# Attention, gated product and routed experts in one kernel: keys of nine tiles moved ahead, first counts in halves, a new split of the products, four banks for the first expert

**Profiler page.** One profiled execution on the slowest core, in us unless ns is written; L12 is line 12 of the kernel. 1 busy time (PEld: TensorE's weight loads), 2 busy tenths in 40 slices (PEclk: granted clock), 3 DMA queues, 4 the chain that ended last, 5 costly groups with the idle time before them and its releaser, 6 DMA issues.

```text
span 605.7 us, 13230 instructions
## 1 busy us (share of the span) xinstructions
PE 591.8 (98%) x4696; PEld 504.7 (83%) x4696; DVE 416.3 (69%) x1326; ACT 289.5 (48%) x692; POOL 321.7 (53%) x279
## 2 busy tenths in 40 slices
PE   8999999999999999999999999999999999999995
PEld 6777778999999899899878877777778889888893
DVE  4777751232256439989889998889857767767670
ACT  5999983333333332422413224243436765667640
POOL 8677753455456455545447561000088686667741
PEclk9999999999999999999999999999999999999998
DMA  7424292555654473464113151412569767886400
GB/s 245 154 92 148 87 325 68 122 108 107 184 166 139 144 197 114 140 173 143 36 48 146 54 193 40 154 53 71 225 220 384 250 237 235 304 284 237 162 27 27
DMA packets 98112, 94.52 MB, mean 156 GB/s; under 512 B 26440, under 2 KB 75880, under 8 KB 97408
## 3 DMA queue, kind: packets, MB, share of 16 engines
q1 hardware_dynamic: 95712, 86.97, 46.1%
q0 software_dynamic: 2048, 6.29, 3.2%
q10 hardware_dynamic: 288, 0.41, 0.2%
HBM read 87.27 MB, written 6.39 MB: 155 GB/s over the span
## 4 chain that ended last, share of the span: by engine, by line
PE 78%; DVE 15%; ACT 3%; issue 3%; POOL 0%; ACTq 0%; DVEq 0%; POOLq 0%
PE bank L1422 12%; PE bank L1303 11%; PE bank L1305 11%; PE bank L1304 11%; PE bank L1519 8%; PE bank L1542 5%; PE bank L1521 4%; PE bank L1243 3%; PE bank L1294 3%; PE bank L1227 3%; DVE ge L957 2%; DVE ge L959 2%; PE bank L1316 2%; ACT pe_sb L706 2%; DVE ge L975 1%
## 5 line engine op out<-in xcount | busy, mean ns | idle before, releaser
L563 POOL TENSOR_TENSOR wl_ab<-raw_ab,wh_ab 128x1024 fp32r<-128x1024 f32 x46 | 110.2, 2396 | 106.3 <-ACT wh_ab L678 106.3
L1303 PE MATMUL bank<-xh,wh_ab 128*128 128x384 f32 x384 | 130.3, 339 | 1.2 <-DVE hid L1003 1.2
L1305 PE MATMUL bank<-xh,wl_ab 128*128 128x384 f32 x384 | 128.5, 335 | 0.0
L1304 PE MATMUL bank<-xl,wh_ab 128*128 128x384 f32 x384 | 128.4, 334 | 0.0
L678 ACT ACTIVATE wh_ab<-raw_ab 128x1024 fp32r<-128x1024 f32 x46 | 48.8, 1061 | 137.1 <-PE bank L1305 124.7
L634 POOL TENSOR_TENSOR w2l<-w_raw,w2h 128x1024 fp32r<-128x1024 f32 x32 | 75.7, 2391 | 34.5 <-DVE w1l L1112 34.3
L1003 DVE TENSOR_TENSOR hid<-hid,bank 128x384 f32<-128x384 f32 x48 | 26.5, 553 | 80.9 <-ACT hid L694 80.9
L1303 PEld LDWEIGHTS bank<-xh,wh_ab 128*128 128x128 f32 x384 | 72.0, 188 | 7.6 <-issue 7.0
L1519 PE MATMUL bank<-xg,w1h 128*128 128x384 f32 x256 | 73.4, 359 | 0.2 <-DVE xg L1141 0.2
L1304 PEld LDWEIGHTS bank<-xl,wh_ab 128*128 128x128 f32 x384 | 72.1, 188 | 0.0
L1305 PEld LDWEIGHTS bank<-xh,wl_ab 128*128 128x128 f32 x384 | 72.1, 188 | 0.0
(11 more groups left out here) (163 smaller groups left out, 1205.6 us busy)
## 6 DMA issues: line engine op xcount, KB each, us to landing
w_sb<-in_moe_w_dram SPq DMA_DIRECT2D x8, 2048.0 KB, 8.2
w_raw<-in_moe_w_dram SPq DMA_DIRECT2D x32, 512.0 KB, 7.9
raw_ab<-in_moe_w_a_dram SPq DMA_DIRECT2D x48, 256.0 KB, 3.2
raw_ab<-in_moe_w_b_dram SPq DMA_DIRECT2D x48, 256.0 KB, 3.6
raw_out<-in_moe_w_out_dram SPq DMA_DIRECT2D x24, 256.0 KB, 2.6
lb<-logit_rows SPq DMA_DIRECT2D x4, 1536.0 KB, 6.5
v_sb<-in_v_dram SPq DMA_DIRECT2D x8, 384.0 KB
woT<-in_moe_w_outT_dram SPq DMA_DIRECT2D x1, 3072.0 KB, 11.4
```

The costliest lines, as they stand in the source:

```text
L563: pool.tensor_tensor(wl_ab[s % 2][:, :], raw_ab[s % 3][:, :], wh_ab[s % 2][:, :].bitcast(F32), ALU.subtract).then_inc(abl_done, 1)
L1303: pe.matmul(dst, lh, rh, start=first, stop=False)
L1304: pe.matmul(dst, lh, rl, start=False, stop=False)
L1305: return pe.matmul(dst, ll, rh, start=False, stop=last)
```

**Starting point.**

| what | us |
|---|---|
| time, median of 3 runs | 608.34 (608.21 to 609.28) |
| profiled execution | 607.39 |
| its span in the profile | 605.7 |
| TensorE busy | 591.8 (98%) |
| VectorE busy | 416.3 (69%) |
| ScalarE busy | 289.5 (48%) |
| GpSimd busy | 321.7 (53%) |

**Reference program.**

```python
# 1: attention, B=2, H=8, S=768, D=64; key kept if pos < 4 or 0 <= q - k < 128
a = softmax(mask(q @ k.T / 8)); x = (a @ v)            # -> x [1536, 512]
# 2: gated product, 512 -> 1536 -> 512
y = ((x @ w_a) * (x @ w_b)) @ w_out                    # -> y [1536, 512]
# 3: routed experts, E = 8, F = 1024, cap = 1536 // 8 = 192
logits = y @ w_gate                                    # [1536, 8]
order = np.argsort(-logits.flatten())
for idx in order:
    tok, e = idx // E, idx % E
    if assigned[tok] >= 0 or counts[e] >= cap: continue
    assigned[tok] = e; counts[e] += 1
for e in range(E):
    mask = assigned == e
    out[mask] = np.maximum(y[mask] @ w1[e], 0) @ w2[e]
```

**Modification.** The keys of the tiles are worked out in three parts (tiles 0 to 2 in the gated stage, 3 to 8 just before the last chunk's logits are copied, 9 to 11 behind the comparisons), and the first choice, which needs keys alone, stands ahead of the last group count. The comparison with earlier chunks and that with the own chunk are issued apart, the own ones of the first three groups later. The search has steps of 192, 24, 3 and 1 with a base of 512 in its first grid, and three rows in place of four in the last stage. The table of the first stage is added, tiles 0 to 5 to tiles 6 to 11, and TensorE sums six tiles in place of twelve. Of the 432 products 197 stand ahead of the rounds (211 before), 32 in each round (30 before) and 11 behind; 27 (13 before) stand between the last group and the rounds. Z_ROUNDS becomes 11 (12 before), and low parts are made two products earlier in the order. The first expert's transposed input lies in four banks, and its first block takes its eight products in another order.

```diff
--- before.py
+++ after.py
@@ -62,11 +62,16 @@
     GROUPS = (NT - SUMMED) * E
     ROWS = 2 * TC * E + 4 * TC * E
 
-    Y_PLACES = 12
-    Y_FIRST, Y_PER_PAIR, Y_BETWEEN = 48, (12, 13), 13
-    Y_AT_STAGE = [7, 6, 6, 11]
-    STAGES = [(256, 8), (32, 8), (4, 8), (1, 4)]
-    Y_ROUNDS = Y_FIRST + sum(Y_PER_PAIR) * TC * E // 4 + Y_BETWEEN
+    IN_TURN = [(kk, low) for kk in range(KD) for low in (False, True)]
+    LOWS_FIRST = [(0, False), (0, True), (1, True), (1, False), (2, True), (3, True), (2, False), (3, False)]
+    assert KD == 4
+    Y_PLACES = 11
+    Y_PAIRS, Y_BETWEEN = [44, 6, 7] + [13, 12] * (TC * E // 4 - 2) + [13], 27
+    Y_AT_STAGE = [7, 7, 7, 11]
+    Y_AHEAD = 2
+    STAGES = [(192, 8), (24, 8), (3, 8), (1, 3)]
+    HALVED = 1
+    Y_ROUNDS = sum(Y_PAIRS) + Y_BETWEEN
     Z_ROUNDS = -(-Y_ROUNDS // (3 * TY))
     COUNTS = (E - 1) * len(STAGES)
     PIECES = 4
@@ -120,11 +125,11 @@
 
     def window_of_h(z):
 
-        return last_window(3 * TY * z + (2 if by_tile(z) else 2 * TY))
+        return last_window(3 * TY * z + (2 if by_tile(z) else 2 * TY) - Y_AHEAD)
 
     def window_of_out(z):
 
-        return min(last_window(3 * TY * z + (1 if by_tile(z) else TY)), window_of_h(z) - 1)
+        return min(last_window(3 * TY * z + (1 if by_tile(z) else TY) - Y_AHEAD), window_of_h(z) - 1)
 
     def keys(i):
 
@@ -182,6 +187,7 @@
         offer = small("offer", [P, NT, E], F16)
         mids = small("mids", [P, 8, E], F16)
         atleast = small("atleast", [P, NT, 8, E], BF16)
+        halves = ties[:, 0:NT // 2, :, :]
         sat = small("sat", [P, 8, E], F16)
         cut = small("cut", [P, E], F16)
         pos_c = small("pos_c", [P, NT, E], F32)
@@ -354,6 +360,12 @@
         CNT, POS = banks[6], banks[6]
         IDX = [banks[7][:, 0:2 * E], banks[6][:, P:P + 2 * E]]
         H2_, XG_, O2_ = banks[0:4], banks[4:6], banks[6:8]
+
+        def xg_place(e, kk):
+
+            if e == 0:
+                return (banks[4], banks[5], banks[2], banks[3])[kk], 0
+            return XG_[kk % 2], kk // 2 * CAP
         SUM = [bank[:, 2 * CAP:2 * CAP + FIRST] for bank in H2_]
         SUM_REST = [bank[:, 0:REST] for bank in H2_]
 
@@ -543,7 +555,7 @@
                 if j + 1 < FG:
                     pool.wait_ge(cleared, 9 + j)
             for i, (w, m) in enumerate(STAGES):
-                pool.iota(steps16[i][:, :, :], pattern=[[w, m], [0, E]], base=0, channel_multiplier=0,
+                pool.iota(steps16[i][:, :, :], pattern=[[w, m], [0, E]], base=BIG - N if i == 0 else 0, channel_multiplier=0,
                           allow_small_or_imprecise_dtypes=True).then_inc(consts, 1)
             pool.iota(iota_cap[:, :], pattern=[[1, CAP]], base=0, channel_multiplier=0,
                       allow_small_or_imprecise_dtypes=True).then_inc(consts, 1)
@@ -811,9 +823,10 @@
                     act.wait_ge(h2_ready, KF * e)
                 act.wait_ge(xg_ready, e + 1)
                 for kk in range(KD):
-                    if kk >= 2:
+                    if e >= 1 and kk >= 2:
                         act.wait_ge(xg_outV, KD * e + kk - 1)
-                    act.activation(xg[:, kk, 0:CAP], XG_[kk % 2][:, kk // 2 * CAP:(kk // 2 + 1) * CAP],
+                    bank, at = xg_place(e, kk)
+                    act.activation(xg[:, kk, 0:CAP], bank[:, at:at + CAP],
                                    ACT.Copy).then_inc(xg_outA, 1)
 
             for j in range(4):
@@ -970,11 +983,17 @@
                 if m >= 4:
 
                     dve.wait_ge(ge_counted, m - 3)
-                c, own = t // TC, P * (t % TC + 1)
+                c = t // TC
                 earlier = g[:, 0:C * c].rearrange("p (c t) -> p c t", c=c)
                 dve.tensor_scalar(earlier, lb[:, 0:c, e, :], li, 0.0, ALU.is_ge, ALU.add,
                                   accum_out=rank_parts[:, t, e, 0:1]).then_inc(ge_ready, 1)
-                dve.scalar_tensor_tensor(out=g[:, C * c:C * c + own], in0=lb[:, c, e, 0:own], scalar=li,
+
+            def compare_own(t, e):
+
+
+                m = group_of(t, e)
+                c, own = t // TC, P * (t % TC + 1)
+                dve.scalar_tensor_tensor(out=ge[m % 4][:, C * c:C * c + own], in0=lb[:, c, e, 0:own], scalar=L[:, t, e:e + 1],
                                          in1=OWN[:, C - own:C], op0=ALU.is_ge, op1=ALU.mult,
                                          accum_out=rank_parts[:, t, e, 1:2]).then_inc(ge_diag, 1)
 
@@ -995,6 +1014,7 @@
                         dve.wait_ge(lb_in[c - 1], 16)
                         dve.wait_ge(l_in[c - 1], 16 * TC)
                     compare(TC * (c - 1) + k, f - F_COMPARE)
+                    compare_own(TC * (c - 1) + k, f - F_COMPARE)
 
             def h_part(s):
                 c, f = s // NF, s % NF
@@ -1009,8 +1029,33 @@
                     compare_of_step(s, 0)
                     compare_of_step(s, 1)
 
+            routes = 0
+
+            def link(ins):
+
+                nonlocal routes
+                ins.then_inc(routed, 1)
+                routes += 1
+                dve.wait_ge(routed, routes)
+
+            def keys_of(first, end):
+
+                of, n = slice(first, end), end - first
+                mine = L[:, of, :].unsqueeze(3).broadcast_to([P, n, E, E])
+                other = L[:, of, :].unsqueeze(2).broadcast_to([P, n, E, E])
+                link(dve.tensor_tensor(beats[:, of, :, :], other, mine, ALU.is_gt))
+                link(dve.tensor_tensor(ties[:, of, :, :], other, mine, ALU.is_equal))
+                link(dve.tensor_tensor(ties[:, of, :, :], ties[:, of, :, :],
+                                       lower[:, :, :].unsqueeze(1).broadcast_to([P, n, E, E]), ALU.mult))
+                link(dve.tensor_tensor(beats[:, of, :, :], beats[:, of, :, :], ties[:, of, :, :], ALU.add))
+                link(dve.tensor_reduce(worse[:, of, :], beats[:, of, :, :], AX.X, ALU.add))
+                link(dve.tensor_scalar(key[:, of, :], worse[:, of, :], -1.0, float(E), ALU.mult, ALU.add))
+
             for s in range(STEPS):
                 h_part(s)
+                if s == 2 * NF + 1:
+                    dve.wait_ge(l_in[0], 16 * TC)
+                    keys_of(0, TC)
                 if s - 1 in GATE_AT:
                     gate_sums(GATE_AT.index(s - 1))
                 if s % NF == 0 and s > 0:
@@ -1024,53 +1069,45 @@
             compare_of_step(STEPS - 1, 0)
             compare_of_step(STEPS - 1, 1)
             compare_of_step(STEPS - 1, 2)
+            keys_of(TC, (NC - 1) * TC)
             l_copy(NC - 1)
             dve.wait_ge(l_out, 1)
 
-            n = 0
-
-            def link(ins):
-
-                nonlocal n
-                ins.then_inc(routed, 1)
-                n += 1
-                dve.wait_ge(routed, n)
-
             def over_t(ap):
                 return ap.unsqueeze(1).broadcast_to([P, NT] + list(ap.shape[1:]))
 
 
-            mine = L[:, :, :].unsqueeze(3).broadcast_to([P, NT, E, E])
-            other = L[:, :, :].unsqueeze(2).broadcast_to([P, NT, E, E])
-            link(dve.tensor_tensor(beats[:, :, :, :], other, mine, ALU.is_gt))
-            link(dve.tensor_tensor(ties[:, :, :, :], other, mine, ALU.is_equal))
-            link(dve.tensor_tensor(ties[:, :, :, :], ties[:, :, :, :], over_t(lower[:, :, :]), ALU.mult))
-            link(dve.tensor_tensor(beats[:, :, :, :], beats[:, :, :, :], ties[:, :, :, :], ALU.add))
-            link(dve.tensor_reduce(worse[:, :, :], beats[:, :, :, :], AX.X, ALU.add))
-            link(dve.tensor_scalar(key[:, :, :], worse[:, :, :], -1.0, float(E), ALU.mult, ALU.add))
-
-            dve.wait_ge(lb_in[NC - 1], 16)
-            for e in range(E):
-                for t in range(NT - TC, NT):
-                    compare(t, e)
+            def choose(of):
+
+                link(dve.tensor_reduce(best[:, :], of[:, :, :], AX.X, ALU.max))
+                link(dve.tensor_tensor(chosen[:, :, :], of[:, :, :],
+                                       best[:, :].unsqueeze(2).broadcast_to([P, NT, E]), ALU.is_equal))
+
+            def choose_again():
+
+                link(dve.tensor_tensor(avail[:, :, :], Rn[:, :, :], over_t(cut[:, :]), ALU.is_ge))
+                link(dve.tensor_tensor(keyed[:, :, :], avail[:, :, :], key[:, :, :], ALU.mult))
+                choose(keyed)
+
+            last = [(t, e) for e in range(E) for t in range(NT - TC, NT)]
+            for i, (t, e) in enumerate(last):
+                compare(t, e)
+                if i == TC:
+                    dve.wait_ge(lb_in[NC - 1], 16)
+                    for ahead in last[0:TC]:
+                        compare_own(*ahead)
+                if i >= TC:
+                    compare_own(t, e)
             dve.wait_ge(ge_ready, GROUPS)
             dve.wait_ge(ge_diag, GROUPS)
             link(dve.tensor_reduce(parts[:, :, :], rank_parts[:, :, :, :], AX.X, ALU.add))
             link(dve.tensor_tensor(parts[:, 0:SUMMED, :], parts[:, 0:SUMMED, :], rank_more[:, :, :], ALU.add))
```

(68 more changed lines are left out.)

**Effect.** Change in run time: -0.3%.

The kernel after takes 606.24 us (606.01 to 606.48, 6 runs) where the kernel before, in the same comparison, takes 608.11 us (607.68 to 609.28, 6 runs): a ratio of 0.997, 95% interval 0.996 to 0.998, so 1.87 us faster. The span of the profiled execution went from 605.7 to 604.5 us, 1.2 us less.

A forecast was written before the change was run, and what follows sets the result against it. TensorE and VectorE were taken as both nearly full around the rounds, VectorE setting the pace wherever a low part falls into a stage. The sum was 608.3 - 2.5 + 1.5 - 0.4 = 606.9 us, range 604.9 to 608.8.

The forecast's parts named there:

- Three terms of the sum: Whole kernel: first count 2.5 us gained, rounds 1.5 us given back, first expert about 0.4 us of holes closed.
- the path by which the gain was to reach the experts: Behind the rounds: first gather follows the last store of y, which follows TensorE's products; about 1.0 us of gain arrives.
- First count: Ahead of the rounds: TensorE has 14 products fewer, 3.3 us, less about 0.8 us waiting; first count 2.5 us earlier.
- the time that six tiles' keys take: Before the copy of the last logits: six tiles' keys overrun VectorE's idle time by about 1.1 us.
- Rounds: In the seven rounds: 3.7 us more on VectorE, 2.2 exposed, 0.7 gained from dropped counts; 1.5 us given back.
- that credit: In the rounds: TensorE drops 42 count products of 0.03 us, 1.3 us, of which 0.7 us is taken as gained.
- Gather: After the rounds: first gather follows the last store of y at 440.27 us; about 1.0 us of gain reaches it.
- First expert: In the first expert: four banks and the other order close about 0.4 us of holes.
- The forecast's other side: Slower case: VectorE paces every stage, all 3.7 us exposed, first groups 1 us later than reckoned; about 609.2 us.

**Why the prediction held, and which of its steps did not.**

The prediction was 606.9 us, 1.4 us under the 608.3 us of before, with a range of 604.9 to 608.8; 606.24 us was measured, 1.87 us under 608.11. The mechanism, keys out of the way of the first count and products into the waits of the rounds, was right. Three terms of the sum were mis-sized, and the path by which the gain was to reach the experts was wrong. That the sum came so close is partly luck, as two of its errors cancel.

**Main cause.** The keys of nine of the twelve tiles left the stretch between the last logits and the first count (TensorE's sum of the first table of the rounds). VectorE's first full table is ready 3.9 us earlier (366.28 us of the span in place of 370.17), so 14 of TensorE's products can leave that stretch too, and the first count starts 3.34 us earlier. Inside the rounds these products mostly fill time in which TensorE waits for VectorE's tables: the rounds last 2.26 us longer, everything that was added to them included. What is left, 1.1 us, is nearly all of the 1.2 us by which the profiled execution is shorter. With the 14 products alone put back ahead of the rounds (and with them the low parts of one step's two operands, back to GpSimd) the first count came 3.18 us later, counted from the last group count, the rounds were only 1.20 us shorter, and the kernel took 608.24 us, no different from before (ratio 1.0006, 0.9997 to 1.0016). With the keys alone put back in one place it took 615.04 us, and with its 197 products ahead of the rounds also laid among the groups as before 613.7 us. In these two TensorE also ran out of work at the first pair of groups, for 6.24 and 2.6 us, and its clock fell (to 0.75 and 0.81 over the 9 us behind), so their distance is more than VectorE's lateness alone: in the first the table was 5.1 us later than after, the first count 8.2. Both parts of the move are needed.

**First count.** It was forecast 2.5 us earlier, with TensorE waiting 0.8 us for the first pair of groups (the first two of the last chunk's comparisons that it sums), and came 3.34 us earlier. The step that failed is the time that six tiles' keys take. It had been scaled from the old block, 6.93 us for twelve tiles, to 3.5 us for six; they took 2.78 us. Two operations of the old block had run beside GpSimd's low parts, in 1.53 and 2.08 us. Where GpSimd is idle the same operations on half the elements take 0.36 us each. First the two in the kernel before, then in the kernel after:

```profile
319.75 1.53 DVE L1047 TENSOR_TENSOR ties<-ties,lower 128x768 bf16<-128x768 bf16 x1
...
321.32 2.08 DVE L1048 TENSOR_TENSOR beats<-beats,ties 128x768 bf16<-128x768 bf16 x1
```

```profile
316.39 0.36 DVE L1048 TENSOR_TENSOR ties<-ties,lower 128x384 bf16<-128x384 bf16 x1
...
316.79 0.36 DVE L1050 TENSOR_TENSOR beats<-beats,ties 128x384 bf16<-128x384 bf16 x1
```

So the copy of the last logits is delayed 0.44 us, not 1.1, and TensorE does not wait at the first pair. The comparisons begin 6.5 us earlier, where 5.8 had been reckoned. VectorE lost 1.5 us of this again in one subtraction, which GpSimd drew out to 1.81 us, and its full table was ready 3.9 us earlier, as forecast. The 14 products are 3.2 us at 0.23 us each; the forecast had 3.3.

**Rounds.** They were forecast 1.5 us longer and are 2.26 us longer. VectorE's busy time in them rose by 2.7 us (53.93 to 56.65), where the forecast had 3.7 us more work, 2.2 of it exposed, and credited 0.7 us for 42 count products that TensorE no longer makes. The step that failed is that credit, which the halves (the first table's tiles 0 to 5 added on VectorE to tiles 6 to 11) were to bring. Where VectorE is late it does not exist: with the whole first table counted again the kernel took 605.18 us, its rounds 62.34 us in place of 63.37. So the halves are a loss, of 1.0 us by the rounds' length and of 0.7 to 1.1 us by the times. Added alone to the kernel before they made it 609.97 us, 2.2 us slower. The saving on TensorE is 0.17 us a round, but the addition of 0.36 us stands in front of the count, where TensorE waits: in that last kernel its weight loads waited 0.69 us for each table of halves, against 0.35 us a table before. The two errors, 0.84 us too little gained ahead of the rounds and 0.76 us too little given back in them, cancel.

Sixteen-bit operations of VectorE on two tables of 192, 384 and 768 elements take 0.26, 0.36 and 0.56 us in the trace of after, which is 0.16 us and 0.52 ns an element. By that nearly half of each addition of halves is a part that does not shrink with the table. The Trainium skill, in VectorE: DVE Perf Modes, the section on the TRN2 errata, says that an operation that reads SBUF pays a fixed cost on top of its elements, measured at some 150 cycles, which at the 0.96 GHz it gives is an estimated 0.16 us. The traces agree.

**Gather.** The prediction let the gain reach the experts through the last store of y and the first gather. That step was wrong, and that its 1.0 us came out is luck. In all eight kernels the transposes of the gathered rows start 4.60 or 4.61 us after the second index: 439.39 to 444.00 us before, 438.30 to 442.91 after. Before, then after, then the gather and the transposes of the kernel that counts the whole first table:

```profile
439.39 0.16 DVE L1134 SCALAR_TENSOR_TENSOR idx<-idx_f 64x8 int32<-64x8 f32 x1
...
444.00 0.60 PE L1501 MATMUL bank<-ident,yg 128*128 128x128 f32 x4
```

```profile
438.30 0.16 DVE L1178 SCALAR_TENSOR_TENSOR idx<-idx_f 64x8 int32<-64x8 f32 x1
438.51 4.56 PE L1246 MATMUL bank<-y_sb,ident 128*128 128x512 f32 x10 [0.45 <-DVE idx L1178]
...
442.91 0.60 PE L1546 MATMUL bank<-ident,yg 128*128 128x128 f32 x4
```

```profile
438.62 1.15 POOL L627 DMA_INDIRECT yg<-y_rows,idx  x1 [75.79 <-DMA y_rows<-y_sb]
...
442.21 0.60 PE L1546 MATMUL bank<-ident,yg 128*128 128x128 f32 x4
```

What lies between are ten passes of products that only keep TensorE's clock up, 4.56 us, started by the index. After the change the first gather is 1.64 us earlier than before and the transposes only 1.09 us, as the index. And the kernel with the full table gathers at 438.62 us, after at 438.63, yet its transposes are 0.70 us earlier, with its index 0.69 us earlier. The path to the end thus goes from VectorE's last cut over the index and these products. Whether fewer of them would serve was not tried.

**First expert.** Four banks and the other order were put at 0.4 us; with two banks and the old order the first block takes 1.58 us from its first product to its sum, with them 1.42: 0.16 us. The start of the block did not move: from the first transpose to the first product it is 2.33 us before and 2.32 after, and that product still needs the high and the low part of the first quarter of the input. Why no more of the holes closed was not worked out. By the traces the kernel so gains 1.24 us (1.08 up to the last cut and 0.16 here) of the 1.4 that were forecast.

The forecast's other side, 609.2 us with all of VectorE's additions exposed and a late first pair, did not come: TensorE found its first pair ready, and of VectorE's additions only a part was exposed. What the pair of low parts that moved from GpSimd to VectorE (0.685 and 0.952 us) cost was not separated from the rest.

**What to carry to other kernels.**

Where two engines are both nearly full, look for the place where one hands its result to the other on the path, and move work of both out of it together. An operation made earlier on one engine brought nothing here until the other engine's filler left too, and filler was cheap only where that engine waited already. Do not buy a shorter sum on the waiting engine with one more linked operation on the engine it waits for. When a block's time is scaled from a trace, look first at which of its rows were stretched by an engine working beside it.

**What the runs showed of the hardware.**

A small operation of VectorE with two operands in SBUF can take as long as the GpSimd operation beside it. In the trace of after a subtraction on 96 elements, which took 0.26 us in the kernel that works out all keys in one place, took 1.81 us and ended 0.12 us behind GpSimd's subtraction:

```profile
360.65 1.83 POOL L601 TENSOR_TENSOR yhl<-hid,yhh 128x768 fp32r<-128x768 f32 x1
...
360.79 1.81 DVE L1105 TENSOR_TENSOR upper<-base_rn,parts 128x96 f32<-128x96 f32 x1
...
362.63 0.36 DVE L1046 TENSOR_TENSOR beats<-L 128x192 bf16<-128x192 f32 x1
```

The key block of before shows the same with a product and a sum of two tables of 768 elements, 1.53 and 2.08 us where a table of that size takes 0.56. The Trainium skill, in SBUF — State Buffer, the section Who interferes with whom, has the rule: a VectorE instruction with two SBUF inputs contends with a GpSimd instruction that reads SBUF, the port pair they share is an exclusive lock, and the order of issue decides which of the two blocks. The traces agree: GpSimd's instruction had started first in all three, and VectorE's ended behind it. The place of a short linked operation can so cost 1.5 us.

A wait of TensorE cost more than itself. In the kernel that works out all keys in one place TensorE waited 6.24 us for the first pair of groups. The granted clock was 0.84 in the 7 us that hold this wait and 0.75 in the 9 us behind them. The pair's count started 6.4 us later than after and the first count 8.2 us later, so another 1.8 us went behind the wait. Where the products were laid so that this wait was 2.6 us, the clock was 0.81 in the 9 us behind it. In the kernel after, which has no such wait, it was 1.00 from 317 us to the first count.
